# Routing work moved between the steps of a delta-rule scan, and the first expert's loads moved into the router's block

**Trace summary.** How to read it: one execution, slowest core, us unless ns; L and a number is a source line. 1 busy time by engine, 2 the same in 40 slices (tenths; PEclk the granted TensorE clock), 3 DMA queues, 4 the chain that set the end, 5 groups by cost and what they waited for, 6 DMA issues and landing times.

```text
span 552.1 us, 13472 instructions
## 1 busy us (share of the span) xinstructions
PE 460.8 (83%) x5156; PEld 422.6 (77%) x5156; DVE 399.9 (72%) x683; ACT 282.2 (51%) x461; POOL 79.3 (14%) x118
## 2 busy tenths in 40 slices
PE   6714778799969862299999999999986999998997
PEld 6514667689859751188999989898985889998996
DVE  4998769939783445479999999999951469667574
ACT  4412242122322612389989898999950245344343
POOL 3202621121120022101011010101003400000000
PEclk9855865555555965599999999999999699999899
DMA  7670798959700013547646754741002400000202
GB/s 129 122 127 2 270 370 280 312 205 346 245 35 27 4 59 122 200 137 271 203 170 211 256 174 163 254 150 43 30 29 68 118 1 1 1 2 0 87 0 87
DMA packets 73172, 73.30 MB, mean 133 GB/s; under 512 B 41219, under 2 KB 66691, under 8 KB 73126
## 3 DMA queue, kind: packets, MB, share of 16 engines
q1 hardware_dynamic: 53302, 37.64, 23.2%
q10 hardware_dynamic: 15856, 22.81, 11.3%
q0 software_dynamic: 3968, 12.19, 6.7%
HBM read 76.16 MB, written 31.06 MB: 194 GB/s over the span
## 4 chain that ended last, share of the span: by engine, by line
PE 50%; DVE 3%; ACT 2%; DMA 1%; issue 1%; POOLq 0%; POOL 0%; DVEq 0%; ACTq 0%
PE ps L1631 5%; PE ps L1633 5%; PE ps L1632 5%; PE ps L1614 5%; PE ps L1616 5%; PE ps L1615 5%; PE ps L1891 3%; PE ps L1889 3%; PE ps L1890 3%; PE ps L1902 3%; PE ps L1623 3%; PE ps L1903 3%; PE ps L1904 3%; PE ps L1604 1%; PE ps L1869 1%
## 5 line engine op out<-in xcount | busy, mean ns | idle before, releaser
L1572 DVE TENSOR_TENSOR w2l<-raw,w2h 128x768 fp32r<-128x768 f32 x76 | 67.7, 952 | 6.7 <-ACT w2h L1515 6.7
L1572 DVE TENSOR_TENSOR w1l<-raw,w1h 128x1024 fp32r<-128x1024 f32 x54 | 62.9, 1220 | 2.5 <-ACT w1h L1515 0.4
L1515 ACT CAST w2h<-raw 128x768 fp32r<-128x768 f32 x76 | 58.0, 852 | 0.0
L1631 PE MATMUL ps<-w2h,hh 128*128 128x384 f32 x152 | 52.4, 345 | 1.8 <-DVE hl L1577 1.8
L1515 ACT CAST w1h<-raw 128x1024 fp32r<-128x1024 f32 x54 | 53.5, 1067 | 0.1
L1633 PE MATMUL ps<-w2h,hl 128*128 128x384 f32 x152 | 51.0, 336 | 0.0
L1632 PE MATMUL ps<-w2l,hh 128*128 128x384 f32 x152 | 51.0, 336 | 0.0
L1614 PE MATMUL ps<-w1h,xh 128*128 128x512 f32 x114 | 47.0, 412 | 1.5 <-DVE xl L1564 1.5
L1616 PE MATMUL ps<-w1h,xl 128*128 128x512 f32 x114 | 45.2, 396 | 0.0
L1615 PE MATMUL ps<-w1l,xh 128*128 128x512 f32 x114 | 44.8, 393 | 0.0
L1752 ACT ACTIVATE h<-ps 128x384 f32<-128x384 f32 x32 | 15.6, 491 | 55.0 <-PE ps L1891 55.0
(11 more groups left out here) (247 smaller groups left out, 1077.8 us busy)
## 6 DMA issues: line engine op xcount, KB each, us to landing
raw<-in_moe_w_dram SPq DMA_DIRECT2D x57, 512.0 KB
raw<-in_moe_w_dram SPq DMA_DIRECT2D x76, 384.0 KB
x_sorted<-zeros ACTq DMA_DIRECT2D x5, 4416.0 KB, 16.1
x_all<-x_sorted POOLq DMA_DIRECT2D x19, 192.0 KB, 3.4
x_sorted<-x_all POOLq DMA_DIRECT2D x19, 192.0 KB, 2.2
q_nat<-in_q_dram SPq DMA_DIRECT2D x24, 96.0 KB, 3.1
v_nat<-in_v_dram SPq DMA_DIRECT2D x24, 96.0 KB, 3.1
out_dram<-res SPq DMA_DIRECT2D x12, 192.0 KB, 1.9
```

The costliest lines, as they stand in the source:

```text
L1515: act.copy(hi(par), raw).then_inc(s_wh, 1)
L1572: dve.tensor_tensor(lo(par), raw, hi(par).bitcast(F32), ALU.subtract).then_inc(s_wl, 1)
L1631: pe.matmul(psY[par], hh[:, i, c], w2h[:, par, f], start=(f == 0), stop=False)
```

**Old kernel.**

| what | value |
|---|---|
| median of 3 timed runs | 556.25 us |
| profiled execution's own time | 553.79 us |
| span of its profile | 552.1 us |
| PE, DVE, ACT, POOL busy | 460.8, 399.9, 282.2, 79.3 us |
| granted TensorE clock, whole span | 0.830 |
| granted clock, 131 to 144 us | 0.50 |
| granted clock, 144 to 160 us | 0.61 |
| granted clock, 160 to 172 us | 0.50 |
| granted clock, 179 to 187 us | 1.00 |
| granted clock, 205 to 230 us (router, PE busy 3.09 us) | 0.50 |
| r of steps 5, 6, 7, 8 (L662) starts at | 130.65, 144.45, 159.56, 171.88 us |
| r of steps 9, 10, 11 (L662) starts at | 178.92, 186.67, 196.47 us |
| first VectorE instruction of `router` (L1133) | 205.51 us |
| last w1l of `router` (L1387) | 224.18 to 225.41 us |
| first product of the first expert (L1614) | 232.10 us |

**Computes.**

```python
# 1. delta rule, one 48x48 state for each of 2 batches x 8 heads, 768 tokens
for t in range(S):
    y[:, :, t] = einsum('bhd,bhde->bhe', q[:, :, t], state)
    v_old = einsum('bhde,bhd->bhe', state, kt)
    state = state + bt * einsum('bhd,bhe->bhde', kt, vt - v_old)
# 2. top-1 mixture of 8 experts; a token with local gate >= 0.5 keeps the expert of the token before it
    fresh_e = argmax(logits[b, s])
    e = fresh_e if s == 0 or local_gate[b, s] < 0.5 else prev_e
    out[b, s] = p[e] * (relu(x[b, s] @ w1[e]) @ w2[e])
# 3. gated convolution: relu(x @ w_in), 3-tap conv over tokens, sigmoid gate, @ w_out
```

**Change tried.**

- In `attention`, the zero-fill DMAs go out in steps 2 to 6, where they went out in steps 0 to 4. Group 0's `values` stand after the state's addition of step 7 (before: in step 5), its `ranks`, `places`, `positions` in steps 8, 9, 10 (before: 6, 6, 7). Group 1's `values` come in step 9 as before but after the addition, the rest in step 11.
- The split of w_out and w_in into high and low parts stands later in its steps; the low parts of w_in go to step 11.
- The last step forms no new state (`state_mul`, `s_step` left out for n = 11).
- Group 1 is scattered in `router`, ahead of group 2.
- All seven chunks of the first expert's weights are asked for in `router` (before: three of w1 there, four of w2 in `experts`), and so are the rows of the first two tiles, once the scatters have landed.

```diff
@@ attention, ScalarE
-                if n < NZ:
-                    zero_rows(n)
-                if n - 1 in AT:
-                    groups.keep_copy(act, AT[n - 1])
+                if 2 <= n < 2 + NZ:
+                    zero_rows(n - 2)
...
+                if n == 7:
+                    groups.keep_copy(act, 0)
+                if n == 10:
+                    groups.keep_copy(act, 1)
@@ attention, VectorE
-                    if n == 4:
-                        dve.wait_ge(s_tab, tables.count)
-                        groups.constants(dve, ident)
-                    if n in AT:
-                        dve.wait_ge(s_lg, GROUPS[AT[n]][1])
-                        groups.values(dve, AT[n])
-                    if n - 1 in AT:
-                        groups.ranks(dve, AT[n - 1])
-                    if n - 2 in AT:
-                        groups.positions(dve, AT[n - 2])
                     if n == 8:
-                        low_weights(1, wst[:, 1], wst[:, 0], raw2f, 0)
-                        low_weights(1, wst[:, 1], wst[:, 0], raw2f, 1)
+                        groups.ranks(dve, 0)
+                    if n == 9:
+                        groups.places(dve, 0)
+                    if n == 10:
+                        groups.positions(dve, 0)
+                    if n == NSTEP - 1:
+                        groups.ranks(dve, 1)
+                        low_weights(0, wst[:, 3], wst[:, 2], raw1f, 0)
+                        groups.places(dve, 1)
+                        low_weights(0, wst[:, 3], wst[:, 2], raw1f, 1)
+                        groups.positions(dve, 1)
+                        low_weights(0, wst[:, 3], wst[:, 2], raw1f, 2)
+                        low_weights(0, wst[:, 3], wst[:, 2], raw1f, 3)
...
-                s_step(n)
+                if n < NSTEP - 1:
+                    s_step(n)
...
-                if n - 1 in AT:
-                    groups.places(dve, AT[n - 1])
+                if n == 7:
+                    dve.wait_ge(s_tab, tables.count)
+                    groups.constants(dve, ident)
+                    dve.wait_ge(s_lg, GROUPS[0][1])
+                    groups.values(dve, 0)
                 if n == 8:
+                    low_weights(1, wst[:, 1], wst[:, 0], raw2f, 0)
+                if n == 9:
+                    dve.wait_ge(s_lg, GROUPS[1][1])
+                    groups.values(dve, 1)
+                    low_weights(1, wst[:, 1], wst[:, 0], raw2f, 1)
+                if n == 10:
                     low_weights(1, wst[:, 1], wst[:, 0], raw2f, 2)
                     low_weights(1, wst[:, 1], wst[:, 0], raw2f, 3)
-                if n == 10:
-                    for part in range(4):
-                        low_weights(0, wst[:, 3], wst[:, 2], raw1f, part)
@@ attention, TensorE
-                if n - 1 in AT:
-                    groups.rows(pe, AT[n - 1])
-                if n - 2 in AT:
-                    groups.turned(pe, AT[n - 2])
...
-                state_mul(n)
+                if n < NSTEP - 1:
+                    state_mul(n)
...
+                if n == 7:
+                    pe.wait_ge(s_z32c, NG - 1)
+                    groups.rows(pe, 0)
+                if n == 8:
+                    groups.counts(pe, 0)
+                if n == 9:
+                    pe.wait_ge(s_z32c, NG)
+                    groups.turned(pe, 0)
+                if n == 10:
+                    groups.bank_read(pe, 0)
+                    groups.rows(pe, 1)
             pe.wait_ge(s_lg, NSTEP - 1)
+            groups.counts(pe, 1)
             router_x(NSTEP - 1)
+            groups.turned(pe, 1)
             logits(NSTEP - 1)
@@ router
-            for k in range(CD):
+            for k in range(NC):
                 dst, src = weight_load(k, e0)
                 sp.dma_start(dst, src).then_inc(s_raw[k], 16)
...
+            front.scatter(pool, 1)
             groups.scatter(pool, G)
+            front.scattered(pool, 2)
             groups.scattered(pool, 1)
+            pool.wait_ge(s_t, TILE_ROW)
+            for j in range(2):
+                row = pool.value_load(tile_row[0:1, j:j + 1], min_val=0, max_val=x_sorted.shape[0] - P)
+                pool.dma_start(x_all[:, j], x_sorted[bass.ds(row, P), :]).then_inc(s_xs[j], 16)
@@ experts
-            e0, _ = which(0)
-            for c in W2C:
-                dst, src = weight_load(c, e0)
-                sp.dma_start(dst, src).then_inc(s_raw[c], 16)
...
-            x_load(pool, 0, 0)
-            x_load(pool, 1, 1)
```

More of the change, by code:

```diff
@@ L97, in build_program @@
             raw2 = middle.enter_context(nc.sbuf_tensor("raw2", [P, CF, DM], F32))
-            attention(nc, q, k, v, beta, w_gate, w_local, w_in, w_out, wst, wst_room, raw1, raw2, wih, wil, woh, wol, s_wd, s_gh, s_gl,
+            s_xs = [sem(f"s_xs{i}") for i in range(2)]
+            front = attention(nc, q, k, v, beta, w_gate, w_local, w_in, w_out, wst, wst_room, raw1, raw2, wih, wil, woh, wol, s_wd, s_gh, s_gl,
                       ps, ident, x_all, wg, lg, tables, pos_i, x_sorted, s_zero, sem,
@@ L116, in build_program @@
             router(nc, raw1, w1h, w1l, weight_load, s_raw, s_wh, s_wl, x_sorted, ps, ident, x_all, lg,
-                   tables, pos_i, prob, tile_e, tile_new, tile_row, sem, B, S, E, NSTEP, CD, NT)
+                   tables, front, s_xs, pos_i, prob, tile_e, tile_new, tile_row, sem, B, S, E, NSTEP, CD, NC, NT)
             block = outer.enter_context(nc.Block())
-            experts(nc, block, weight_load, s_raw, s_wh, s_wl, raw1, raw2, w1h, w1l, x_sorted, y_sorted, ps, ident, x_all, tile_e, tile_new, tile_row, NTX,
+            experts(nc, block, weight_load, s_raw, s_wh, s_wl, raw1, raw2, w1h, w1l, x_sorted, y_sorted, ps, ident, x_all, tile_e, tile_new, tile_row, s_xs, NTX,
                     s_y, s_yd, conv_w, cw_r, s_cw, sem, E, DM, F, CD, CF, FC2, NC, NT)
@@ L242, in attention @@
             groups.add(g, n0, n1, 6)
-        AT = {n1 + 1: g for g, (n0, n1) in enumerate(GROUPS[:-1])}
         NZ = 5
@@ L409, in _ @@
             pool.wait_ge(s_zero, 16 * NZ)
-            for g in range(len(AT)):
-                groups.scatter(pool, g)
-            groups.scattered(pool, len(AT))
+            groups.scatter(pool, 0)
         @block.scalar
@@ L522, in _ @@
                     root(5)
[L523 to L526, removed]
                 if n:
@@ L536, in _ @@
                     o12_copy(g + 1)
+                if n in (6, 7):
+                    high_weights(1, wst[:, 0], raw2f, n - 6)
+                if n in (9, 10):
+                    high_weights(0, wst[:, 2], raw1f, n - 9)
+                if n == 7:
+                    groups.keep_copy(act, 0)
+                if n == 10:
+                    groups.keep_copy(act, 1)
                 if n == 0:
@@ L878, in out_mul @@
                     pe.wait_ge(s_os, n)
+                pe.wait_ge(s_w, n + 1)
                 for m in range(NP):
@@ L983, in _ @@
                         pe.wait_ge(s_gK, masked_q(EARLY - 1))
-                    if n - 2 in AT:
-                        groups.bank_read(pe, AT[n - 2])
+                    if n == 9:
+                        groups.counts_read(pe, 0)
                     z32(g + 1)
                 out_mul(n)
-                if n - 1 in AT:
-                    groups.counts(pe, AT[n - 1])
                 if n == 0:
@@ L998, in _ @@
                     o12(g + 1)
+                if n == 7:
[3 more added lines that the diff above has]
+                    groups.counts(pe, 0)
+                if n == 9:
+                    pe.wait_ge(s_z32c, NG)
[3 more added lines that the diff above has]
+                    groups.rows(pe, 1)
             pe.wait_ge(s_lg, NSTEP - 1)
+            groups.counts(pe, 1)
             router_x(NSTEP - 1)
+            groups.turned(pe, 1)
             logits(NSTEP - 1)
+    return groups
 TABLE_OPS = 27
@@ L1223, in positions, with counts_read @@
         dve.tensor_scalar(self.pos_i[:, n0:n1], q["bank"][:, 8:8 + n1 - n0], -1.0, None, ALU.add).then_inc(q["s_d"], 1)
+    def counts_read(self, pe, g):
+        pe.wait_ge(self.g[g]["s_d"], self.g[g]["places"])
     def bank_read(self, pe, g):
@@ L1239, in router @@
 def router(nc, raw1, w1h, w1l, weight_load, s_raw, s_wh, s_wl, x_sorted, ps, ident, x_all, lg,
-           c, pos_i, prob, tile_e, tile_new, tile_row, sem, B, S, E, NSTEP, CD, NT):
+           c, front, s_xs, pos_i, prob, tile_e, tile_new, tile_row, sem, B, S, E, NSTEP, CD, NC, NT):
     BE = B * E
@@ L1279, in router @@
         psE = ps[:, 7, 0:NSTEP]
-        TILES, ENDED, TILE_E, TILE_ALL = 3, 6, 8, 13
+        TILES, ENDED, TILE_E, TILE_ALL, TILE_ROW = 3, 6, 8, 13, 15
         block = ctx.enter_context(nc.Block())
@@ L1387, in _, with experts @@
                 dve.tensor_tensor(w1l[:, 0, k], raw1[:, k], w1h[:, 0, k].bitcast(F32), ALU.subtract).then_inc(s_wl, 1)
```

(3 more changed lines are left out.)

**Outcome.** Faster: a run takes 1.5% less time than it did.

The changed kernel takes 547.56 us (546.94 to 548.87, 4 runs) where the kernel before takes 555.89 us (554.74 to 557.26, 4 runs). The ratio is 0.9852, with a 95% interval of 0.9823 to 0.9882, so 8.3 us are gained. The profiled execution took 547.38 us, with a span of 545.7 us.

The account below looks back on a forecast made before the run. It took VectorE as the limit in scan steps 5 to 7, and the row load as TensorE's wait in the experts' block. 7.5 us from the scan plus 4 us from the loads gave 11.5 us: 544.5 us, between 538.5 and 551.

Parts of the forecast that it names:

- The main step: Scan step 6: group 0's routing moved to steps 7 to 11 brings r of step 7 about 6 us earlier.
- a danger: Rival's part: the later zero fill, five times 4.4 MB, still occupies the DMA engines when ScalarE needs w_out.
- the 5.1 us counted for the ranks: Scan step 6: the wait and work of group 0's ranks on VectorE, 5.1 us, taken out of the step.
- the 1.5 us counted for the rest: Scan before r of step 7: group 0's values, places and positions, some 1.5 us more taken off VectorE.
- Step 10 was to give 2.5 us more: Scan step 10: four low-part subtractions, 3.55 us, moved behind r of step 11 give back about 2.5 us.
- the last step nothing: Last scan step: subtractions run beside TensorE's logits and the state update is left out; nothing counted for either.
- The possible extra of 5 us: Scan steps 7 and 8: the missing gap may keep the clock at 1.00, not 0.50; at most 5 us more.
- The rival that put TensorE at 0.50 through steps 9 to 11: Late fill and group 0's chain stall TensorE at clock 0.50; costs 16 us, ends at 561 us; slower given 0.04.
- The term for the row loads: Start of the experts' block: rows asked for earlier save about 4 us of TensorE's 4.5 us wait; router's length unchanged.
- 7.5 us of scan time: Whole scan: it was to end about 7.5 us earlier through the moved routing and low parts.

Follow-up runs that it names:

- the last two experiments: Against the kernel before (556.79 us): the changed kernel with zero fill and early loads put back, 551.13 us; the changed kernel measured once more, 548.83 us.

**Why the prediction was right, and where it was wrong.**

The forecast was 544.5 us, within 538.5 to 551 us; 547.56 us were measured. The direction held, and the gain was 8.3 us and not 11.5 us. The main step, 6 us from clearing step 6 of the scan, held with a smaller size. Two others missed: 4 us from earlier row loads, which did not come, and the zero fill, which was counted as a danger only.

**The main cause was named rightly.** In step 6 of the scan the routing of group 0 stood between r and the state's addition on VectorE, which waited 2.88 us there for a copy and held TensorE up for 4.64 us. With the zero fill and the early loads put back, so that the moved routing groups, the later low parts and the left-out last state update were all that remained, the kernel took 551.13 us against 556.79 us for the kernel before, ratio 0.9902 (0.9855 to 0.9950). That is 5.7 us by the medians, about two thirds of the gain. Step 6, out of which only the groups' work was moved, fell from 15.11 to 10.64 us, 4.5 us.

**A size in it was off.** The forecast had r of step 7 come some 6 us earlier by the groups, from 6.6 us of waits and work taken off VectorE; it was 4.9 us with the zero fill and the loads put back, and 5.2 us with only the fill put back. In the first of these step 6 gave 4.5 us of the 5.1 us counted for the ranks, and VectorE was busy there without a wait; one of its instructions took 1.55 us where its neighbours took 0.4 us. Such an instruction of 1.5 to 1.6 us stands in step 6 of all five traces with the moved groups and of none of the three without; the profile gives no reason for it. Step 5 gave 0.5 us of the 1.5 us counted for the rest, because r of step 6 then waited 1.04 us for TensorE, busy for 12.84 of 13.34 us at a clock of 0.50.

**Step 10 was to give 2.5 us more, and the last step nothing.** Step 10 went from 9.80 to 8.92 us, and the last step grew from 9.04 to 11.22 us. TensorE's granted clock was 0.88 and 0.69 in these steps before and 0.51 and 0.50 after, and r of step 11 now waited 2.30 us for TensorE. In the trace with the fill and the loads put back, the clocks were 0.64 and 0.77 and the steps took 7.51 and 8.88 us, so the size of this term hangs on the clock of the execution. The possible extra of 5 us from a clock of 1.00 in steps 7 and 8 did not come: they had 0.50 and 0.59. The rival that put TensorE at 0.50 through steps 9 to 11 and the kernel at 561 us had its condition met, nearly, in one execution of the changed kernel: with 0.57, 0.50 and 0.50 there it took 554.20 us, and the three steps took 32.61 us instead of 28.44 us, so 4 us more and not 16.

**The term for the row loads failed.** The forecast said that the router's block keeps its length and that 4 us of the 4.5 us before the first expert's transpose are saved. The block went from 20.0 to 24.4 us, and the transpose stayed where it was: 24.52 us after the router's start before, 24.44 us after. With the loads alone added to the kernel before it was 23.98 us, and with the loads taken out of the changed kernel 25.02 us; between the kernels with and without early loads it is about half a microsecond. I had measured the wait from the start of the experts' block and taken it for a wait that an earlier request removes. But the request needs the scattered rows: the last scatter landed at 217.95 us, and the request came at 219.56 us, only 2.3 us earlier than the 221.88 us without early loads. The block then ends 3.8 us later, at 224.2 instead of 220.4 us. As the second tile's request at 220.75 us lands 2.8 us later, at 223.5 us, I take it that the block's end waits for it. All four traces with early loads agree: the next block's first issue comes 0.5 to 0.7 us after that landing, and 2.5 to 2.8 us after the last packet of the seven weight chunks. No run took the second request away, so this is argued and not shown.

**The zero fill was missed as a gain, and its cost came where the forecast had put a danger.** The five DMAs of 4.4 MB now start in step 2, so that steps 0 and 1 are free of them. There, four loads of k had taken 10.2 us from issue to landing beside them, and take 3.0 us now. In the kernel before, ScalarE waited 3.65 us for such a load and VectorE 4.49 us for ScalarE, and with them the next step; r of step 2 comes 6.4 us earlier. The forecast spoke of the later fill only as a danger. The danger was real: the fourth and fifth issue took 2.93 and 5.82 us of ScalarE's queue where each had taken 0.4 us. Moved alone, the fill changed nothing that shows (557.97 against 556.61 us, ratio 0.9979, 0.9926 to 1.0032), since group 0's copy stood right behind the fifth issue and step 6 grew to 19.87 us. With the groups moved away, step 6 took 11.56 us with the late fill and 10.67 us with the early one, and 3.2 us of the 6.4 us were left at the router's start. By timing, the fill and the loads together are worth 2.3 us beside the groups by the medians, which these runs cannot separate from zero.

The Trainium skill's page "DMA: Bandwidth & Descriptors", section "Queues, rings and completion order", says that each DMA engine takes turns, packet by packet, between the queues that have work for it. The trace agrees as far as it goes: the four loads of k were issued from 60.6 us on, beside a fill issued at 57.9 us that took 16.1 us to land, and three of them landed before it, so they shared the engines and did not wait for the fill to end.

So it was partly luck that the total fell into the range: a term of 4 us for the loads that was not there, and 7.5 us of scan time that measured 5.7 us by the medians with the fill and the loads put back, were set against a gain from the fill that was not counted.

**What to carry to other kernels.**

A bulk transfer that nobody waits for is not free: look at the time to landing of the small loads beside it and at how long its own issue holds the engine that sends it, and keep work on the critical path from standing behind that issue. When a request is moved ahead of a block's end, ask what the request itself waits for and whether the block's end will now wait for it. And when work leaves the engine that is the limit, count only up to the point where the next engine becomes the limit, at the clock that engine had.

**What the runs showed of the hardware that I had not expected.**

Nearly the same instructions took very different times on TensorE from one execution to another. In two kernels whose step 9 has the same code, this step took 8.35 us at a granted clock of 1.00 (2.4 GHz) and 13.28 us at 0.50 (1.2 GHz). In the second one TensorE had been busy for all of the 21.8 us of steps 8 and 9 (8.54 and 13.28 us), and the clock stayed at its lower level. The kernel before, timed 17 times beside the last two experiments, took 553.15 to 556.79 us in nine runs and 561.11 to 563.65 us in eight, with nothing between; mean clocks of the whole span were 0.824 to 0.843 in the nine and 0.802 to 0.814 in the eight. A difference of a few microseconds in the late steps of a single trace of this kernel says little before the clocks are compared.

The Trainium skill's page "TensorE: Matmul & The Clock Gate", section "Part 1: The HAM clock gate", says that the lower clock is the default and that activity releases it. Steps 8 and 9 above stayed at the lower clock although TensorE's rows show it busy throughout, so here the measurement decides.

The issue of a DMA by ScalarE is mostly short, but it took 2.98 and 5.07 us with only the zero fill moved, and 2.93 and 5.82 us in the changed kernel, each time for the fourth and fifth fill, whose issue came while earlier transfers kept the DMA engines busy at 383 to 402 GB/s. Busy engines alone do not do it: in the kernel before, the second fill was issued at 69.17 us, 4.9 us before the first had landed and with 356 GB/s moving, and its issue took 0.38 us. What makes an issue long was not tested.
